# Token numbers folded into the lane one-hots, the routing tables behind the gather numbers, and a smaller store count ahead of the last stage's first gather

## The chip, the cores and the metric

One NeuronCore of one Trainium2 chip. The time is the device time of one launch in microseconds; the kernel before takes 703.35 us (median of three runs, 702.48 to 703.36).

## The reference

Three layers follow one another, all in float32, for a batch of 4 sequences of 576 tokens (2304 tokens) of width 512.

```python
# 1: decayed attention without softmax, 8 heads of width 64
ret = (q @ k.T / 8) * gamma_h ** (i - j) * (i >= j);  x = ret @ v
# 2: experts, one of 8 for each token, chosen along the sequence
logits = x @ w_gate                     # 8 a token
local = sigmoid(x @ w_local)
e = argmax(logits) if s == 0 or local < 0.5 else e_of_the_token_before
out = softmax(logits)[e] * (relu(x @ w1[e]) @ w2[e])     # 512 -> 1024 -> 512
# 3: gated spatial layer
h = relu(x @ w_in);  u, v = halves of h (512 each)
v_n = (v - mean) / sqrt(var + 1e-6)
y = (u * (w_spatial @ v_n + b_spatial)) @ w_out
```

## The kernel before

**Attention** (to about 140 us) works on chunks of 96 tokens, 24 of them in all (NT), and writes each token's row to `x_rows` in DRAM, while the weights of experts 0 and 1 are loaded and split into a high and a low part (fp32r products in three passes stand for one float32 product).

**Routing** (lines 1156 to 1252 on DVE, 672 to 704 on TensorE, 512 to 518 on Pool) gives each token a slot: slots are grouped in tiles of 128, an expert's tokens fill whole tiles, and there are at most 25 tiles (TILES). `r_pos` is the slot number of every token, `r_tile` and `r_lane` its tile and its lane in it. To invert this, i.e. to find for each slot its token, the kernel makes for each chunk t a one-hot matrix of lanes, `r_lanehot[:, t, :]` (96 tokens x 128 lanes), and one of tiles, `r_tilehot` (96 x 26), multiplies the latter with the token numbers on Pool (`r_tiletok`), and adds up 24 products on TensorE: tiles x lanes. DVE copies the sum (`r_slots`), TensorE turns it to lanes x tiles, and DVE casts it into `slot_token`, from which Pool takes the row numbers of its gathers. DVE makes the lane one-hots of chunks 0 to 19 (`NT_DVE`), Pool those of 20 to 23. Between its one-hots and its copy of the sum, DVE works out the small tables: the expert of each tile, when its weights are ready, where they lie (`tile_off`), and the end of every expert (`expert_end`, `half_end`, `live_stores`). Behind the cast it works out the probabilities (`r_prob`), which TensorE turns; slots and probabilities (`lists_sb`) then go through DRAM to be laid out by batch (`slot_of`, `prob_of`).

**Experts** (about 160 to 467 us). Pool gathers tile t of the tokens into `xg[:, t, :]`; DVE copies it to `x_cur` (`x_to`), TensorE turns it (`turn_x`), ScalarE writes its high part `xt_hi` and DVE the rest `xt_lo`, and TensorE multiplies with w1 (`first_product`) and, after the relu and another turn, with w2 (`second_product`). The output is copied by DVE (`y_of`) and stored by ScalarE's queue to `y_slots` (`store_y`). Tiles behind the last one in use do only two products of each group. Pool splits the weights of experts 2 to 7, then the first six pieces of the last stage's.

**Last stage** (from about 467 us). For each batch, Pool gathers the expert outputs from `y_slots` into `y_in` in five row tiles; ScalarE scales them by the probability (`scale`), TensorE turns them (`turn_4`), ScalarE and DVE split them into high and low parts (`x4_hi_of`, `x4_lo_of`), and TensorE computes v (`v_4`), u, the spatial product and the output. For batch 0 all this starts when the experts end.

Order is written out by hand: each engine has its own program, and the counters (semaphores) let it wait for the others. SP's queue holds, in order: b_rows, the store of the lists, their five reloads (`lists_tok`), seven fills of `y_slots` with zero rows, the loads of the experts' weights, those of the last stage, the outputs. Pool's holds: the one-hots, 25 gathers (the landing of each is awaited after the third one behind it is issued; then `x_gathered` is raised), the weight splits, the first gather of the last stage, its five last splits, and the gathers of batches 1 to 3.

Of the kernel before, what the change touches and what calls it, by code (L numbers as in the profile page):

```python
# [24 lines left out]
I32 = mybir.dt.int32  # L25
# [28 lines left out]
def build(nc, q_t, k_t, k_n, v_n, w_gate, w_local, w1, w2, w_in, w_spatial_t, b_spatial, w_out, out,  # L54
# [91 lines left out]
    half_end = place("half_end", [1, E], I32)  # L146
    live_stores = place("live_stores", [1, 1], I32)
# [25 lines left out]
    x_sb = place("x_sb", [C, 2, NC, P + G], F32)  # L173

# [3 lines left out]
    def scratch(name, shape, dtype=F32):  # L178
        return place("r_" + name, shape, dtype)
# [12 lines left out]
    r_before = scratch("before", [C, 1 + NT * E + NT])  # L192

    r_need = scratch("need", [C, E], I32)
    r_tiles = scratch("tiles", [C, E], I32)
    r_end = scratch("end", [C, 1 + E])
# [8 lines left out]
    r_tilehot = scratch("tilehot", [C, NT, TILE_COLS])  # L205
    r_tiletok = scratch("tiletok", [C, NT, TILE_COLS], F32R)
    r_slots = scratch("slots", [TILE_COLS, P])
    NT_DVE = NT - NT // 6
# [4 lines left out]
    cursor[0] = max(cursor[0], rest + 4 * TILES * D)  # L213
# [4 lines left out]
    r_sel = scratch("sel", [C, NT])  # L218

# [7 lines left out]
    ht_hi = place("ht_hi", [P, KF, P], F32R)  # L227
    ht_lo = place("ht_lo", [P, KF, P], F32R)
    y_sb = place("y_sb", [P, D], F32)

# [48 lines left out]
    with ExitStack() as ctx:  # L279
# [40 lines left out]
        tile_tok = sem("tile_tok")  # L320
        tables_ready = sem("tables_ready")
        probs_done = sem("probs_done")
# [159 lines left out]
        def _(pool):  # L482
# [7 lines left out]
            for i in range(B // 2):  # L490
                for half in range(2):
                    for hp in range(HP):
# [5 lines left out]
                        for h in range(2):  # L498
# [33 lines left out]

            with pool.Fori(2, E) as e:
                last = pool.value_load(expert_end[0:1, ds(e - 2, 1)], min_val=1, max_val=TILES + 1)
                half_last = pool.value_load(half_end[0:1, ds(e - 2, 1)], min_val=1, max_val=2 * TILES + 1)
                pool.wait_ge(h_ready, half_last)
                for j in range(NP_E):
                    if j == NP_E // 2:
                        pool.wait_ge(y_ready, last)
                    n = e * NP_E + j  # L540
                    pool.wait_ge(stage_in[j % HP], 16 * (2 * e + j // HP + 1))
                    hi, lo = (w[:, :, j * PIECE:(j + 1) * PIECE][:, ds(e % 2, 1), :].rearrange("p a w -> p (a w)") for w in (w_hi, w_lo))
                    hold(pool)
                    nc.gpsimd.tensor_tensor(hi, stage[:, j % HP, :], zero[:, 0:1].broadcast_to([P, PIECE]), ALU.add).then_inc(hi_done, 1)  # L544
                    pool.wait_ge(hi_done, n + 1 + 2 * NP_E)
                    nc.gpsimd.tensor_tensor(lo, stage[:, j % HP, :], hi.bitcast(F32), ALU.subtract).then_inc(split_done, 1)  # L546
# [51 lines left out]
        def _(pe):  # L598
# [92 lines left out]
            pe.wait_ge(tile_tok, 1)  # L691
            nc.tensor.transpose(ps[0:NT, 6, 0:C], r_pos[:, :], ident[0:C, 0:C])
            for t in range(NT):
                if t < NT_DVE:
                    pe.wait_ge(lane_hot, t + 1)
                else:
                    pe.wait_ge(lane_hot_rest, t + 1 - NT_DVE)
# [38 lines left out]
            def turn_x(t, first=False):  # L736
                pe.wait_ge(x_here, t + 1)
                if not first:
                    pe.wait_ge(xt_lo_done, t)
                for k in range(KD):  # L740
                    mm = nc.tensor.transpose(ps[:, 4, k * P:(k + 1) * P], x_cur[:, k * P:(k + 1) * P], ident[:, :])  # L741
                mm.then_inc(xt_ready, 1)
# [171 lines left out]
        def _(act):  # L914
# [158 lines left out]
        def _(dve):  # L1073
# [9 lines left out]
            dve.wait_ge(consts_in, 16)  # L1083

# [109 lines left out]
            def first_chunk(col):  # L1194
# [27 lines left out]
                            ALU.is_equal).then_inc(slots_split, 1)  # L1222
            for t in range(NT_DVE):
                V.tensor_scalar(r_lanehot[:, t, :], cc("lane_no", C), r_lane[:, t:t + 1], None, ALU.is_equal).then_inc(lane_hot, 1)
            end = r_end[:, 1:1 + E]

            step(V.tensor_tensor(r_done[:, :, :], cc("tile_no", 1)[:, 0:TILES].rearrange("p (t a) -> p t a", a=1).broadcast_to([1, TILES, E]),
# [6 lines left out]
            V.tensor_scalar(half_end[:, :], end[0:1, :], 2.0, 1.0, ALU.mult, ALU.add)  # L1234
# [3 lines left out]
            step(V.tensor_scalar(tile_off[:, :], r_eti[:, :], float(W), None, ALU.mult))  # L1238
# [12 lines left out]
            dve.wait_ge(pe_step, 9)  # L1251
            V.tensor_copy(lists_sb[:, :, :].rearrange("t a p -> t (a p)"), ps[0:NT, 6, 0:2 * C]).then_inc(lists_ready, 1)


            def x_to(t, first=False):
                dve.wait_ge(x_gathered, t + 1)
                if not first:
                    dve.wait_ge(xt_ready, t)
# [19 lines left out]
            x_to(0, True)  # L1278
            xt_lo_of(0)
            x_to(1)  # L1280
            xt_lo_of(1)
# [110 lines left out]
```

## Time and profile before

| | |
|---|---|
| median of three runs | 703.35 us |
| the profiled execution | 706.71 us |
| its span (first to last instruction) | 704.9 us |
| TensorE (PE) matmuls busy | 660.7 us, 94% of the span |
| DVE / ScalarE / Pool busy | 285.3 / 219.6 / 363.4 us |
| granted TensorE clock over the span | 0.973 of full |

All times below are microseconds from the start of the span. PE is TensorE, PEld its weight loads, DVE VectorE, ACT ScalarE, POOL GpSimd, SPq the issuing of transfers on SyncE's queue. A clock of 0.50 is 1.2 GHz, 1.00 is 2.4 GHz.

### The profile page before, as it was taken

The page shows a single profiled execution, that of the slowest core. Times are in us where ns is not written, and L with a number is a line of the kernel's source. Part 1 is how long each engine was busy: PE and PEld are TensorE (multiplying, and loading weights), DVE is VectorE, ACT ScalarE, POOL GpSimd, SP SyncE. Part 2 cuts the span into 40 slices and gives each one's busy share as a digit, 9 for nine tenths or more (in the row PEclk, how much of TensorE's full clock was granted, in tenths as well). Part 3 has the DMA queues.
Part 4 walks back from the last instruction along what each step waited for, and adds up shares of the span by engine and source line. Part 5 has one row for each costly group of instructions (what it writes and reads, how often), then busy time and mean ns, then how long its engine had stood idle before and what let it go on. Part 6 is the DMA issues. An engine that isn't in the chain of part 4 may idle for free.

```text
span 704.9 us, 13528 instructions
## 1 busy us (share of the span) xinstructions
PE 660.7 (94%) x4252; PEld 544.0 (77%) x4253; DVE 285.3 (40%) x598; ACT 219.6 (31%) x504; POOL 363.4 (52%) x226
## 2 busy tenths in 40 slices
PE   3999999936999999999999999979999999999998
PEld 2677777624778888888888888757987998998896
DVE  2666666582313332331233323236363065066031
ACT  1454554501221222222122222244433334244212
POOL 3645664226559999999999978666020020000000
PEclk9999999956999999999999999989999999999999
DMA  9999999107733434444443442342021011100101
GB/s 254 289 269 276 253 272 260 38 17 248 278 111 130 149 131 148 133 144 139 134 149 134 147 135 77 94 129 68 1 67 60 7 33 65 36 0 12 56 1 67
DMA packets 60424, 88.34 MB, mean 125 GB/s; under 512 B 5272, under 2 KB 33592, under 8 KB 60280
## 3 DMA queue, kind: packets, MB, share of 16 engines
q1 hardware_dynamic: 41976, 64.40, 31.3%
q10 hardware_dynamic: 14944, 12.24, 5.3%
q0 software_dynamic: 3472, 11.28, 5.3%
q8 instruction: 20, 0.33, 0.2%
q14 instruction: 12, 0.10, 0.0%
HBM read 71.89 MB, written 17.84 MB: 127 GB/s over the span
## 4 chain that ended last, share of the span: by engine, by line
PE 90%; DVE 3%; DMA 2%; issue 2%; ACT 1%; POOL 1%; SPq 0%; ACTq 0%; DVEq 0%; POOLq 0%
PE ps L726 32%; PE ps L716 25%; PE ps L658 5%; PE ps L617 4%; PE ps L760 3%; PE ps L628 3%; PE ps L723 3%; PE ps L714 2%; PE ps L727 2%; PE ps L717 2%; PE ps L646 2%; PE ps L641 2%; PE ps L741 2%; PE ps L894 1%; DMA x_rows<-x_sb 1%
## 5 line engine op out<-in xcount | busy, mean ns | idle before, releaser
L546 POOL TENSOR_TENSOR w_lo<-stage,w_hi 128x1024 f32 x48 | 115.5, 2406 | 8.0 <-POOL w_hi L544 8.0
L544 POOL TENSOR_TENSOR w_hi<-stage,zero 128x1024 f32 x48 | 92.6, 1929 | 6.1 <-issue 6.1
L716 PE MATMUL ps<-w_lo,w_hi 128*128 128x288 f32 (+2 forms) x268 | 92.3, 344 | 0.0
L500 POOL TENSOR_TENSOR q_blocks<-q_in,consts_sb 64x576 f32<-64x576 f32 x32 | 44.8, 1401 | 56.7 <-PE ps L646 44.7
L726 PE MATMUL ps<-w_lo,xt_hi 128*128 x184 | 73.3, 398 | 0.0
L726 PE MATMUL ps<-w_lo,ht_hi 128*128 x184 | 72.5, 394 | 0.2 <-issue 0.2
L1264 DVE TENSOR_TENSOR xt_lo<-ps,xt_hi 128x512 fp32r<-128x512 f32 x25 | 17.3, 692 | 131.7 <-ACT xt_hi L971 131.7
L716 PE MATMUL ps<-w_hi,w_lo 128*128 128x512 f32 (+2 forms) x201 | 69.2, 344 | 0.0
L716 PE MATMUL ps<-w_hi 128*128 128x512 f32 (+2 forms) x201 | 69.2, 344 | 0.0
L984 ACT CAST ht_hi<-ps 128x512 fp32r<-128x512 f32 x50 | 26.9, 591 | 121.2 <-PE ps L760 121.2
L978 ACT ACTIVATE h_sb<-ps 128x512 f32<-128x512 f32 x50 | 29.6, 597 | 110.4 <-PE ps L727 91.1
L726 PE MATMUL ps<-w_hi,ht_hi 128*128 x161 | 63.2, 392 | 0.0
L726 PE MATMUL ps<-w_hi,ht_lo 128*128 x161 | 62.7, 390 | 0.0
L617 PE MATMUL ps<-q_blocks,k_in 128*96 128x192 f32 x192 | 48.5, 337 | 11.2 <-POOL q_blocks L500 11.2
L726 PE MATMUL ps<-w_hi,xt_lo 128*128 x138 | 55.2, 400 | 0.0
L716 PEld LDWEIGHTS ps<-w_lo,w_hi 128*128 128x128 f32 (+1 forms) x268 | 49.8, 186 | 6.1
L726 PE MATMUL ps<-w_hi,xt_hi 128*128 x138 | 54.5, 395 | 0.0
L1340 DVE TENSOR_TENSOR s_sb<-ps,b_rows 128x576 f32<-128x576 f32 x16 | 12.1, 758 | 100.3 <-PE ps L717 100.3
L658 PE MATMUL ps<-ident_gate,x_turned 128*96 128x137 f32 x192 | 45.9, 321 | 1.7 <-ACT x_sb L941 1.7
L1276 DVE COPY y_sb<-ps 128x512 f32<-128x512 f32 x25 | 17.3, 692 | 72.3 <-PE ps L727 66.9
L569 POOL COPY slot_now<-slot_of 128x5 int32 (+1 forms) x4 | 0.9, 236 | 78.6 <-PE ps L812 78.6
L726 PEld LDWEIGHTS ps<-w_lo,xt_hi 128*128 128x128 f32 x184 | 35.3, 192 | 7.3
(188 smaller groups left out, 1487.1 us busy)
## 6 DMA issues: line engine op xcount, KB each, us to landing
stage<-in_w SPq DMA_DIRECT2D x64, 512.0 KB, 3.6
y_slots<-y_sb ACTq DMA_DIRECT2D x25, 256.0 KB
q_in<-in_q_t SPq DMA_DIRECT2D x16, 288.0 KB, 4.1
kn_in<-in_k_n SPq DMA_DIRECT2D x16, 288.0 KB, 6.2
k_in<-in_k_t SPq DMA_DIRECT2D x16, 288.0 KB, 5.8
v_in<-in_v_n SPq DMA_DIRECT2D x16, 288.0 KB, 7.4
x_rows<-x_sb ACTq DMA_DIRECT2D x16, 288.0 KB, 5.7
out<-out_sb SPq DMA_DIRECT2D x16, 256.0 KB, 2.0
```

Of the source, the lines that this page charges most:

```text
L500: nc.gpsimd.tensor_tensor(q_blocks[d, u, h, :].rearrange("p (c t) -> p c t", c=NC), q_in[d, u, :].rearrange("p (c t) -> p c t", c=NC), q_d ...
L544: nc.gpsimd.tensor_tensor(hi, stage[:, j % HP, :], zero[:, 0:1].broadcast_to([P, PIECE]), ALU.add).then_inc(hi_done, 1)
L546: nc.gpsimd.tensor_tensor(lo, stage[:, j % HP, :], hi.bitcast(F32), ALU.subtract).then_inc(split_done, 1)
L617: nc.tensor.matmul(score_ps[:, k, :], k_in[:, hp, c * C:(c + 1) * C], q_blocks[:, u, :, c * C:(c + 1) * C]).then_inc(scores_ready, 1)
L628: mm = nc.tensor.matmul(state_ps[d, :], k_dec[:, hp % 2, c, d], v_in[:, hp, c, d])
L658: nc.tensor.matmul(turn_ps, x_turned[:, k, :], ident_gate[:, hp, :]).then_inc(turned, 1)
L716: nc.tensor.matmul(to, *p, start=False, stop=False)
L723: nc.tensor.matmul(to, *first, start=True, stop=False)
L726: nc.tensor.matmul(to, *p, start=False, stop=False)
L760: mm = nc.tensor.transpose(ps[:, 2 + half, k * P:(k + 1) * P], h_sb[:, half * BANK + k * P:half * BANK + (k + 1) * P], ident[:, :])
L978: nc.scalar.activation(h_sb[:, half * BANK:(half + 1) * BANK], ps[:, half, :], ACT.Relu).then_inc(h_copied, 1)
L984: nc.scalar.copy(ht_hi[:, 4 * half:4 * half + 4, :].rearrange("p k t -> p (k t)"), ps[:, 2 + half, :]).then_inc(ht_hi_done, 1)
```

## The change

Routing. The token number goes into the lane one-hot as a second operation of the same instruction; Pool makes every third chunk's (`ON_POOL = range(0, NT, 3)`), 8 in all, and DVE 16. The operands of the 24 products change places, so that the sum comes out as lanes x tiles, and DVE casts it straight into `slot_token`. Pool's product, the copy `r_slots` and its transpose are gone. The small tables follow the cast, under a counter of their own (`tables_done`), and so do five small DVE instructions that work out `early_stores`; the tile numbers they start from are copied once at the start of the program (`tile_row`). Some scratch buffers move, since the gathers now write where they lay while they are still read.

```diff
-            pool.wait_ge(slots_split, 2)
-            nc.gpsimd.tensor_tensor(r_tiletok[:, :, :], r_tilehot[:, :, :],
-                                    cc("token_no", C).rearrange("p (t a) -> p t a", a=1).broadcast_to([C, NT, TILE_COLS]),
-                                    ALU.mult).then_inc(tile_tok, 1)
-            for t in range(NT_DVE, NT):
-                nc.gpsimd.tensor_scalar(r_lanehot[:, t, :], cc("lane_no", C), r_lane[:, t:t + 1], None,
-                                        ALU.is_equal).then_inc(lane_hot_rest, 1)
+            pool.wait_ge(slots_split, 1)
+            for t in ON_POOL:
+                nc.gpsimd.tensor_scalar(r_lanehot[:, t, :], cc("lane_no", C), r_lane[:, t:t + 1], cc("token_no", C)[:, t:t + 1],
+                                        ALU.is_equal, ALU.mult).then_inc(lane_hot_rest, 1)
...
-                mm = nc.tensor.matmul(ps[0:TILE_COLS, 2, 0:P], r_tiletok[:, t, :], r_lanehot[:, t, :],
+                mm = nc.tensor.matmul(ps[:, 2, 0:TILE_COLS], r_lanehot[:, t, :], r_tilehot[:, t, :],
                                       start=t == 0, stop=t == NT - 1)
             mm.then_inc(pe_step, 1)
-            pe.wait_ge(routed_code, 5)
-            nc.tensor.transpose(ps[:, 3, 0:TILE_COLS], r_slots[:, :], ident[0:TILE_COLS, 0:TILE_COLS]).then_inc(pe_step, 1)
-            pe.wait_ge(probs_done, 1)
-            nc.tensor.transpose(ps[0:NT, 6, C:2 * C], r_prob[:, :], ident[0:C, 0:C]).then_inc(pe_step, 1)
...
             end = r_end[:, 1:1 + E]
+            dve.wait_ge(pe_step, 7)
+            V.tensor_copy(slot_token[:, :], ps[:, 2, 0:TILES]).then_inc(tables_ready, 1)
...
-            V.tensor_scalar(live_stores[:, :], end[0:1, E - 1:E], 16.0, None, ALU.mult)
...
-            dve.wait_ge(pe_step, 7)
-            V.tensor_copy(r_slots[:, :], ps[0:TILE_COLS, 2, 0:P]).then_inc(routed_code, 1)
-            dve.wait_ge(pe_step, 8)
-            V.tensor_copy(slot_token[:, :], ps[:, 3, 0:TILES]).then_inc(tables_ready, 1)
+            at_last = (E - 1) * NT
+            step(V.scalar_tensor_tensor(out=r_earlyi[:, :], in0=r_before[0:1, at_last + NC:at_last + NC + 1], scalar=float(P - 1),
+                                        in1=r_before[0:1, at_last:at_last + 1], op0=ALU.add, op1=ALU.subtract))
+            step(V.tensor_scalar(r_earlyi[:, :], r_earlyi[:, :], float(P), None, ALU.max))
+            step(V.tensor_scalar(r_earlyi[:, :], r_earlyi[:, :], 7, None, ALU.arith_shift_right))
+            step(V.tensor_tensor(r_early[:, :], r_earlyi[:, :], end[0:1, E - 2:E - 1], ALU.add))
+            V.tensor_scalar(early_stores[:, :], r_early[:, :], 16.0, None, ALU.mult).then_inc(tables_done, 1)
```

The first token tile. TensorE waits for the first gather itself and turns it out of `xg`; DVE's `x_to(0)` is gone. TensorE and Pool wait for `tables_done` before they read the tables. The transpose of the probabilities stands behind the first product of tile 0, and DVE's copy of the lists behind `x_to(1)`.

```diff
-            x_to(0, True)
             xt_lo_of(0)
             x_to(1)
+            dve.wait_ge(pe_step, 8)
+            V.tensor_copy(lists_sb[:, :, :].rearrange("t a p -> t (a p)"), ps[0:NT, 6, 0:2 * C]).then_inc(lists_ready, 1)
             xt_lo_of(1)
...
             turn_x(0, True)
+            pe.wait_ge(tables_done, 1)
             live_end = pe.value_load(expert_end[0:1, E - 1:E], min_val=1, max_val=TILES + 1)
             first_product(0)
+            pe.wait_ge(probs_done, 1)
+            nc.tensor.transpose(ps[0:NT, 6, C:2 * C], r_prob[:, :], ident[0:C, 0:C]).then_inc(pe_step, 1)
             turn_x(1)
```

The last stage. Pool's first gather waits for `early_stores` stores (the tiles of experts 0 to 6 and those that hold batch 0's tokens of expert 7), and Pool scales batch 0's rows itself; ScalarE's five `scale(0, j)` are gone.

```diff
-            live = pool.value_load(live_stores[0:1, 0:1], min_val=16 * E, max_val=16 * TILES)
-            pool.wait_ge(y_stored, live)
+            early = pool.value_load(early_stores[0:1, 0:1], min_val=16 * E, max_val=16 * TILES)
+            pool.wait_ge(y_stored, early)
             hold(pool)
             gather(0)
+            for j in range(NJ):
+                R = ROWS[j]
+                pool.wait_ge(y_here[j], 16)
+                nc.gpsimd.tensor_scalar(y_in[0:R, j, :], y_in[0:R, j, :], prob_of[0:R, j, 0:1], None,
+                                        ALU.mult).then_inc(y_scaled_done, 1)
             pool.wait_ge(y_ready, TILES + 1)
...
-            scale(0, 0)
-            scale(0, 1)
             for j in range(NJ):
                 x4_hi_of(0, j, True)
-                if j + 2 < NJ:
-                    scale(0, j + 2)
```

## Rows read from the trace of the kernel before

**Rows 1.** The page's fourth part: the chain that ended last, by engine.
```profile
PE 90%; DVE 3%; DMA 2%; issue 2%; ACT 1%; POOL 1%; SPq 0%; ACTq 0%; DVEq 0%; POOLq 0%
```

**Rows 2.** Chain of waits, 150 to 167 us: start, duration, what.
```profile
150.54 0.81 DVE r_tilehot L1220
151.35 5.03 DVE r_lanehot L1224 x20
...
156.38 0.28 DVE r_done L1227
...
158.16 0.29 DVE r_slots L1240
...
158.84 0.20 DVE slot_token L1242
...
159.31 1.16 POOL xg L527
...
162.93 0.44 DVE x_cur L1259
...
166.12 0.79 PE ps L723
```

**Rows 3.** Instructions of lines 1224, 517, 513, 531: ns min/median/max, first and last start.
```profile
L1224 DVE TENSOR_SCALAR r_lanehot<-consts_sb,r_lane x20: 270/276/1258, 151.3 to 156.1; 96x128 fp32r<-96x128 f32 x20
...
L517 POOL TENSOR_SCALAR r_lanehot<-consts_sb,r_lane x4: 636/666/807, 152.8 to 154.9; 96x128 fp32r<-96x128 f32 x4
...
L513 POOL TENSOR_TENSOR r_tiletok<-r_tilehot,consts_sb x1: 1342/1342/1342, 151.5 to 151.5; 96x624 fp32r<-96x624 f32 x1
...
L531 POOLq EVENT_SEMAPHORE  x25: 17/17/17, 162.9 to 203.0; - x25
```

**Rows 4.** Groups of Pool's instructions by shape: busy us, mean ns, idle before.
```profile
L544 POOL TENSOR_TENSOR w_hi<-stage,zero 128x1024 f32 x48 | 92.6, 1929 | 6.1 <-issue 6.1
...
L556 POOL TENSOR_TENSOR w_hi<-stage,zero 128x576 fp32r<-128x576 f32 x5 | 5.7, 1146 | 0.0
```

**Rows 5.** Timeline of DVE, 160 to 166 us: start, duration, instruction.
```profile
160.63 0.18 DVE L1250 TENSOR_TENSOR probs_sb<-r_sel,r_sum 96x24 f32<-96x24 f32 x1
...
165.18 0.69 DVE L1264 TENSOR_TENSOR xt_lo<-ps,xt_hi 128x512 fp32r<-128x512 f32 x1 [1.83 <-ACT xt_hi L971]
```

**Rows 6.** Stretches: length, PE busy (count), granted clock, DMA share, GB/s.
```profile
172.00:173.00 1.00, 1.00 (x6) 0.84 0.65 234
...
472.00:473.00 1.00, 1.00 (x6) 0.66 0.00 0
```

**Rows 7.** Chain of waits, 466 to 473 us.
```profile
466.93 0.70 DVE y_sb L1276
...
468.12 1.34 ACT y_in L1010 x2
...
471.31 1.12 PE ps L812 x4
```

**Rows 8.** Timeline of Pool, ScalarE's queue and TensorE, 439 to 470 us.
```profile
439.29 0.35 ACTq L989 DMA_DIRECT2D y_slots<-y_sb  x1
...
452.35 0.18 POOL L569 COPY slot_now<-slot_of 128x5 int32<-128x5 int32 x1
...
463.42 0.99 POOL L577 DMA_INDIRECT y_in<-y_slots,slot_now  x1 [10.88 <-DMA y_slots<-y_sb]
...
468.47 0.90 POOL L577 DMA_INDIRECT y_in<-y_slots,slot_now  x1 [0.30 <-issue]
...
468.90 1.97 PE L812 MATMUL ps<-ident_sb,y_in 128*128 128x128 f32 x8 [2.01 <-ACT y_in L1010]
```

**Rows 9.** Timeline of SP's queue, 161 to 165 us, and TensorE at 190 us.
```profile
161.61 0.37 SPq L444 DMA_DIRECT2D lists<-lists_sb  x1
164.48 1.63 SPq L448 DMA_DIRECT2D lists_tok<-lists  x5
...
190.11 0.13 PEld L786 LDWEIGHTS ps<-ident_sb,lists_tok 20*128 20x128 f32 x1 [0.17 <-issue]
```

More of the change, by code:

```diff
@@ L145, in build @@
     expert_end = place("expert_end", [1, E], I32)
-    half_end = place("half_end", [1, E], I32)
-    live_stores = place("live_stores", [1, 1], I32)
+    half_end = place("half_end", [1, E + 2], I32)
+    early_stores, r_earlyi = half_end[:, E:E + 1], half_end[:, E + 1:E + 2]
+    r_early = place("r_early", [1, 1], F32)
+    tile_row = place("tile_row", [1, TILES], F32)
     r_posi = place("slots_sb", [C, NT], I32)
@@ L204, in build @@
     r_lanehot = scratch("lanehot", [C, NT, P], F32R)
[L205 to L208, printed above, removed]
+    r_tilehot = scratch("tilehot", [C, NT, TILE_COLS], F32R)
+    ON_POOL = range(0, NT, 3)
+    cursor[0] = rest + 4 * TILES * D
+    r_before = scratch("before", [C, 1 + NT * E + NT])
+    r_end = scratch("end", [C, 1 + E])
     r_done = scratch("done", [1, TILES, E])
@@ L211, in build @@
     r_eti = scratch("eti", [1, TILES], I32)
-    cursor[0] = max(cursor[0], rest + 4 * TILES * D)
+    assert cursor[0] <= rest + 4 * (TILES + 1) * D
+    cursor[0] = x_sb_end
     r_hot = scratch("hot", [C, E, NT], F32R)
@@ L218, in build @@
     r_sel = scratch("sel", [C, NT])
+    r_end_of_all = cursor[0]
     cursor[0] = rest
@@ L531, in _ @@
                     pool.sem_inc(x_gathered, 1)
+            pool.wait_ge(tables_done, 1)
+            hold(pool)
             with pool.Fori(2, E) as e:
@@ L736, in turn_x @@
             def turn_x(t, first=False):
-                pe.wait_ge(x_here, t + 1)
-                if not first:
+                if first:
+                    pe.wait_ge(x_gather[0], 16)
+                else:
+                    pe.wait_ge(x_here, t)
                     pe.wait_ge(xt_lo_done, t)
                 for k in range(KD):
-                    mm = nc.tensor.transpose(ps[:, 4, k * P:(k + 1) * P], x_cur[:, k * P:(k + 1) * P], ident[:, :])
+                    x = xg[:, 0, k * P:(k + 1) * P] if first else x_cur[:, k * P:(k + 1) * P]
+                    mm = nc.tensor.transpose(ps[:, 4, k * P:(k + 1) * P], x, ident[:, :])
                 mm.then_inc(xt_ready, 1)
@@ L1221, in _ @@
                             r_tile[:, :].rearrange("p (t a) -> p t a", a=1).broadcast_to([C, NT, TILE_COLS]),
-                            ALU.is_equal).then_inc(slots_split, 1)
-            for t in range(NT_DVE):
-                V.tensor_scalar(r_lanehot[:, t, :], cc("lane_no", C), r_lane[:, t:t + 1], None, ALU.is_equal).then_inc(lane_hot, 1)
+                            ALU.is_equal).then_inc(tile_hot, 1)
+            for t in range(NT):
+                if t not in ON_POOL:
+                    V.tensor_scalar(r_lanehot[:, t, :], cc("lane_no", C), r_lane[:, t:t + 1], cc("token_no", C)[:, t:t + 1],
+                                    ALU.is_equal, ALU.mult).then_inc(lane_hot, 1)
             end = r_end[:, 1:1 + E]
-            step(V.tensor_tensor(r_done[:, :, :], cc("tile_no", 1)[:, 0:TILES].rearrange("p (t a) -> p t a", a=1).broadcast_to([1, TILES, E]),
+            dve.wait_ge(pe_step, 7)
+            V.tensor_copy(slot_token[:, :], ps[:, 2, 0:TILES]).then_inc(tables_ready, 1)
+            step(V.tensor_tensor(r_done[:, :, :], tile_row[:, :].rearrange("p (t a) -> p t a", a=1).broadcast_to([1, TILES, E]),
                                  end[0:1, :].rearrange("p (a e) -> p a e", a=1).broadcast_to([1, TILES, E]), ALU.is_ge))
@@ L1233, in _ @@
             V.tensor_scalar(expert_end[:, :], end[0:1, :], 1.0, None, ALU.add)
[L1234 to L1235 removed]
+            V.tensor_scalar(half_end[:, 0:E], end[0:1, :], 2.0, 1.0, ALU.mult, ALU.add)
             step(V.tensor_copy(r_eti[:, :], r_et[:, :]))
             step(V.tensor_scalar(r_eti[:, :], r_eti[:, :], 1, None, ALU.bitwise_and))
[L1238 to L1242 removed]
+            V.tensor_scalar(tile_off[:, :], r_eti[:, :], float(W), None, ALU.mult)
+            at_last = (E - 1) * NT
[5 more added lines that the diff above has]
+            V.tensor_scalar(early_stores[:, :], r_early[:, :], 16.0, None, ALU.mult).then_inc(tables_done, 1)
             dve.wait_ge(act_step, 1)
@@ L1250, in _, with x_to @@
             V.tensor_tensor(r_prob[:, :], r_sel[:, :], r_sum[:, :], ALU.mult).then_inc(probs_done, 1)
-            dve.wait_ge(pe_step, 9)
-            V.tensor_copy(lists_sb[:, :, :].rearrange("t a p -> t (a p)"), ps[0:NT, 6, 0:2 * C]).then_inc(lists_ready, 1)
-            def x_to(t, first=False):
+            def x_to(t):
                 dve.wait_ge(x_gathered, t + 1)
-                if not first:
-                    dve.wait_ge(xt_ready, t)
+                dve.wait_ge(xt_ready, t)
                 V.tensor_copy(x_cur[:, :].rearrange("p (a d) -> p a d", a=1), xg[:, ds(t, 1), :]).then_inc(x_here, 1)
```

21 lines of the change are left out of this document (14 added, 7 removed).

## The prediction

> **What bounds the kernel now.** I read the chain of waits first: TensorE holds 90% of it [rows 1], so a change that takes no TensorE work away can only pay where TensorE stands still. Two such places matter here. The first is the routing step between attention and the experts [rows 2]: from 151.35 to 166.12 us the chain is DVE one-hots, DVE table steps, the turned slot table, Pool's gather and DVE's copy of the first token tile. The second is the hand-over to the last stage [rows 7]: DVE's copy of the last expert output at 466.93, ScalarE's two scalings at 468.12, and only then TensorE's third group of transposes at 471.31. All else follows in both kernels in the same order, so I forecast the shift of these two places. The profiled execution took 706.71 us around its span of 704.92; the median of the runs is 703.35. I work out differences inside the profiled one and take them from 703.35.
>
> **Part 1, routing.** Before, DVE built 20 lane one-hots in 5.03 us and Pool 4. After the 20, DVE did the tables of tile numbers (156.38 to 158.16: 1.78 us), copied the sum, had it turned, and copied it again; the gather numbers were cast at 158.84 and Pool's first gather ran at 159.31, 0.47 later [rows 2]. Now Pool makes 8 and DVE 16, the sum arrives with slots on the partitions, and the tables come behind it.
>
> DVE: the tile one-hots end at 151.35 as before. The 20 ran from 151.27 to about 156.35 with one of 1258 ns among them; without that one they came every 0.2 us [rows 3] ((156.1 - 152.9)/16). Sixteen take 3.3 us and end near 154.7: not the limit.
>
> Pool: it waited for the tile one-hots (ready 151.35) to start its product with the token numbers, 1342 ns, which is gone; it now starts when the lanes are ready, before DVE's 0.81 us for the tile one-hots [rows 2], at 150.6. Its lane one-hots cost 636 to 807 ns, median 666, with one operation [rows 3]. With a second operation and a second scalar pointer no row of Pool stands. Lower end: the same 0.67. Upper end: Pool's copy of 1024 columns takes 1929 ns and of 576 takes 1146 [rows 4], a line of 1.75 ns a column with 0.14 us ahead; 128 columns would be 0.36, so a pointer and its operation now cost 0.31, and another such pair gives 0.98. I take 0.70, near the row with the same shape. Eight make 5.6 us: 150.6 + 5.6 = 156.2, and 0.3 for a first one held up beside DVE's tile one-hots: 156.5. Ends: 156.0 and 158.8.
>
> TensorE: Pool's last is one-hot 21 of 0 to 23, so three products follow it. A group of four transposes at half clock takes 1.12 [rows 7], 0.28 each as an upper bound; with 0.2 each the sum is complete at 157.1 and DVE casts it there instead of at 158.84: **-1.75** (ends -2.3 and +0.6). Gone with it are the copy of 26x128, the transpose and the second wait. Pool's three instructions between (wait, gather) are the same, so the 0.47 stays.
>
> First token tile: TensorE now waits for the gather itself and turns it out of the gather buffer. DVE's copy (162.93, 0.44) and its hop go: **-0.5**. The release of that copy is Pool's counter, 162.9 [rows 3], 3.6 us after the gather's start, and I take this as the landing.
>
> What is now behind the cast: the tables, 1.78 as before, plus five small ones for the new store count at no more than the cast's 0.20 each: 1.0. The end is 157.3 + 2.8 = 160.1. TensorE reads them once its transposes are issued, at about 161.9, so 1.8 us cover it. Then DVE's probabilities, from 159.04 to 160.81 before [rows 2, 5], 1.8 us: they end at 161.9, and DVE is needed for the low half of the turned tile, at 165.18 before, now 162.9. A cover of 1.0; if Pool's one-hots are slower both ends move together, so the cover stays.
>
> The probabilities' transpose moves behind the first expert product and DVE's copy of both lists with it: from 161.2 to about 172. On SP's queue these are ahead of the lists' store (161.61), their five reloads (164.48), seven fills of zero rows and the loads of expert 2. TensorE asks for the reloaded lists at 190.11 [rows 9], now 187.8. Store 172.4, reloads 175.3, all issued by 177; with a landing of about 3 they are there at 180: 7 us of cover. The extra transpose costs 0.1. Fills and weight loads come 11 us later, away from the first gathers.
>
> TensorE's clock: half (1.2 GHz) through routing, full (2.4 GHz) from 172.3 (granted 0.84 in 172 to 173 [rows 6]), 6.2 us after the first product's start. If it keeps this distance the shift is clean. If it comes at 172.3 all the same, 2.2 us more pass at half clock, of which half is lost: +1.1. If it comes 3.8 after, as in the second place (below), it gives 1.1. I take 0.
>
> **Part 2, the last stage's first gather.** Pool waited until all live stores were done; it issued the five gathers at 463.42 to 469.4 [rows 8]. Now it needs expert 6's end plus the tiles that batch 0 needs of expert 7. The reference's routing of these inputs gives 47 such tokens, of 261: one tile of three, 21 of 23 tiles. The output of tile 20 is stored from 439.29. Pool finishes the weight splits at 452.35, so nothing waits there: gathers from 453 (1.25 us apart) to 459.5. Then Pool scales five tiles, formerly ScalarE's work. 128x512 on Pool by the line above is 1.03, with 0.31 for the pointer 1.34; five are 6.7 and end at 466.2, the first at 461. TensorE is free for its transposes at 466.95, when the last expert product is done (DVE copies it from 466.93). Even at twice that price the third scaled tile is there at 467.5, wanted at 468.9.
>
> So TensorE starts at 466.95 instead of 468.90, and runs the second group without a wait; the third starts after 1.97 [rows 8], at 468.92 instead of 471.31: -2.4. The new limit right behind is ScalarE: its store of the last output (DVE's copy ends 467.63, issue to 468.05) must go before the high half of the turned tile, ready at 468.07; 0.6 and 0.7 later the low half exists, 469.4, still before TensorE's third group is through (470.0). The clock takes part back: half until 472.68 before (0.66 in 472 to 473 [rows 6]), 3.8 us after the restart at 468.90. With that distance it rises at 470.7 and 1.8 us at half clock lie behind the third group instead of 1.4: +0.2. If it rises only at 472.7 it is 3.8: +1.2. I take 0.6: **-1.8**.
>
> Pool's five spatial splits start at 467 instead of 469.4; no cost. One more tiny DVE copy ahead of the first mask, and the transpose above: **+0.1**, ends 0 and 0.3. DVE's last-stage work is unchanged.
>
> Sum: -1.75 - 0.5 - 1.8 + 0.1 = -3.95, 699.4.
>
> **A rule against it.** Rows 3 show both sides of Pool and DVE together: one DVE one-hot took 1258 ns, beside Pool's 1342 ns product, but the 17 beside and after Pool's four one-hots kept their 0.2 us. The Trainium skill ("SBUF — State Buffer", section "Who interferes with whom") says that DVE's tensor_scalar in its two-port modes and a GpSimd instruction exclude each other for a whole instruction. By that rule, the 1258 ns agrees and the 0.2 us beside Pool's one-hots does not show it; it is the mechanism of rival A.
>
> **Rivals.**
> A: the one-hots of the two engines take turns. 151.35 + 8 x 0.67 + 16 x 0.2 = 159.9, the cast at 160.5: +1.7 in place of -1.75, sum -0.5, 702.9. For: the 1258 ns. Against: the spacing beside Pool's one-hots. 0.12.
> B: the clock does not come along at either place (+1.1 and +0.6), or SP's lists are late: 701.1. For: the distance differed between the two rises. 0.13.
> C: the early gather isn't early. Should a later store be what batch 0 waits for, the gathers run as before and Pool's scalings come behind all five: 469.4 + 3 x 1.34 = 473.4 for the third against 471.31: +2.1; sum -0.1, 703.3. Against: the count above. 0.04.
> D, slower: Pool's two-operation one-hot is dear. Each of eight is on the path: from 1.2 us (150.6 + 9.6 = 160.2, cast 160.8: +2.0) the gain of the rest, -2.2, is nearly eaten; the sign changes at 1.23. At 1.5 the cast is at 163.2, +4.4: sum +2.2, 705.6. For: no row of Pool has two operations. Against: one costs 0.67. 0.06.
>
> **How the numbers follow.** The forecast has 0.65. Range 697.4 to 702.6: below, both clocks favourable (-1.1, -0.4) with Pool at 0.67 (-0.5); above, rival B and most of A. What a measurement of this kernel can tell from no change is about 0.2%, 1.4 us: 701.9 to 704.8 is "same". Faster: 0.65, 0.13 and a little of A, 0.79; same: most of A and C, 0.14; slower: D, 0.07.
>
> **What would show it.** DVE's cast of the gather numbers near 157.1, first product near 163.9; one-hots on Pool near 0.7; tables done before 161.9; no idle TensorE at the turned lists. Gathers from 453, five Pool scalings of about 1.3, TensorE's turn with no wait at the last stage. Wrong if Pool's one-hots exceed 1 us, if DVE shows many one-hots over 0.5, or if TensorE waits longer for its first high/low tile of the last stage.

## The result and the profile after

The changed kernel takes 703.09 us (median of 12 runs, 702.44 to 703.89) beside 704.38 for the kernel before on the same chip. The ratio is 0.9976 [0.9965, 0.9988]: 1.7 us faster, where 3.95 had been forecast. The 703.09 lies outside the range of 697.4 to 702.6; put on the 703.35 of before by the ratio it would be 701.7, inside it, so it is the gain that is far too small. The profiled execution took 702.6 us around a span of 700.8. A second series of the same kernel gave 0.9961 [0.9946, 0.9977].

First the chain of waits by engine, the page's fourth part, of the kernel after. It answers to [rows 1].

```profile
PE 93%; DMA 2%; DVE 2%; ACT 1%; issue 1%; POOL 0%; ACTq 0%; DVEq 0%; POOLq 0%
```

TensorE holds 93% instead of 90%: there is less standing still, yet the time hardly fell. So something in TensorE's own work seems to have grown. The chain through routing, after, beside [rows 2] (start, duration, what):

```profile
149.20 0.09 DVE r_lane L1232
...
149.48 1.57 POOL r_lanehot L521
...
151.18 1.59 PE ps L713 x6
...
152.80 0.82 PE ps L713 x3
...
153.63 0.81 PE ps L713 x3
...
154.45 3.15 PE ps L713 x12
...
157.62 0.20 DVE slot_token L1243
...
158.10 3.57 DMA xg<-x_rows,slot_token
...
161.71 1.13 PE ps L755 x4
...
164.42 0.79 PE ps L734
```

From the end of the lanes to the cast it is 157.62 - 149.29 = 8.33 us. Before it was 158.84 - 150.52 = 8.32. The 1.75 us did not come. From the cast to the first product it is 6.80 instead of 7.28, as forecast. The instructions behind it, by line (ns min/median/max, first and last start), after:

```profile
L521 POOL TENSOR_SCALAR r_lanehot<-consts_sb,r_lane x8: 782/834/1556, 149.5 to 155.9; 96x128 fp32r<-96x128 f32 x8
...
L713 PEld LDWEIGHTS ps<-r_tilehot,r_lanehot x24: 285/333/338, 151.1 to 157.1; 96*128 96x128 f32 x24
...
L1239 DVE TENSOR_SCALAR r_lanehot<-consts_sb,r_lane x16: 331/336/427, 150.0 to 154.0; 96x128 fp32r<-96x128 f32 x16
```

and the same load of TensorE before:

```profile
L698 PEld LDWEIGHTS ps<-r_lanehot,r_tiletok x24: 117/119/168, 152.9 to 156.8; 96*26 96x26 f32 x24
```

The sum in gather form has the lane one-hots as its loaded operand: 128 columns instead of 26, 333 ns instead of 119 at the half clock. The 24 products run from 151.18 to 157.59, 0.267 us each, without a gap over 0.03. That looks as if TensorE's loads set the pace, but they don't. In the chain above the groups of products start at 151.18, 152.80, 153.63 and 154.45, each just behind the end of one of Pool's one-hots. Those come 0.8 us apart, with three products for each. The last ones, from the timeline of 156.0 to 156.3 and of 157.1 to 157.5 us, after:

```profile
155.93 0.78 POOL L521 TENSOR_SCALAR r_lanehot<-consts_sb,r_lane 96x128 fp32r<-96x128 f32 x1
...
156.77 0.81 PE L713 MATMUL ps<-r_tilehot,r_lanehot 96*128 96x26 f32 x3
```

Product 21 starts at 156.77, 0.06 us after Pool's last one-hot ends at 156.71. The sum follows Pool from its first product to its last.

The last stage, chain of waits after, beside [rows 7]:

```profile
465.66 0.70 DVE y_sb L1294
...
466.39 0.35 ACTq L1006
...
466.86 0.59 ACT w_hi L1032
...
467.54 0.70 DVE w_lo L1325
...
468.29 0.50 PE ps L725
```

Pool's timeline there, after, beside [rows 8]:

```profile
453.29 0.99 POOL L583 DMA_INDIRECT y_in<-y_slots,slot_now  x1 [1.77 <-DMA y_slots<-y_sb]
...
459.29 7.73 POOL L594 TENSOR_SCALAR y_in<-y_in,prob_of 128x512 f32<-128x512 f32 x5
```

From the last expert output's copy to the first product of the last stage: 2.63 us. In the kernel before it was 5.15, from 466.93 to this product (timeline, before):

```profile
472.08 0.76 PE L714 MATMUL ps<-w_hi 128*128 128x512 f32 x1
```

The store of the output on ScalarE's queue, then the two halves of the turned tile are what stands between, as the prediction said. The expert stage, rows of 22 products that recur once a tile in the chain of waits, before:

```profile
260.13 5.05 PE ps L726 x22
...
272.47 5.05 PE ps L726 x22
```

and after:

```profile
256.88 5.13 PE ps L737 x22
...
269.39 5.13 PE ps L737 x22
```

A tile takes 12.51 us after and 12.34 before, with the same instructions on the same shapes. The prediction has no term for this. The stretches of all kernels below, in us, are from starts in their traces (one execution each): L is the start of the instruction that writes the lanes (it ends 0.17 later, so C is 0.17 more than the 8.33 above); C from there to the cast; F to the first expert product; E to the last output's copy; V to the first product of the last stage; R from there to the end; T the distance of two tiles.

```
                   L      C     F      E      V      R       T
before            150.3  +8.5  +7.3  +300.8  +5.2  +232.8  12.34
null_before       151.8  +8.5  +7.4  +297.4  +6.5  +234.6  12.34
after             149.1  +8.5  +6.8  +301.2  +2.6  +232.5  12.51
after_again       149.7  +8.5  +6.8  +301.6  +2.6  +232.5  12.51
routing_only      149.2  +8.5  +6.8  +301.5  +5.2  +233.9  12.51
gather_only       148.1  +9.2  +7.3  +300.8  +2.6  +232.5  12.51
before_shifted    148.4  +8.5  +7.3  +301.0  +5.2  +233.1  12.51
after_320         149.6  +8.5  +6.9  +297.8  +2.6  +232.6  12.34
after_256         149.9  +8.5  +6.9  +300.7  +2.6  +232.5  12.50
xt_320            152.7  +8.5  +6.8  +297.3  +2.6  +232.5  12.34
xt_448            149.8  +8.5  +6.8  +301.8  +2.6  +232.6  12.52
xt_384            149.6  +8.5  +6.9  +295.9  +2.6  +232.9  12.25
before_384        150.4  +8.5  +7.3  +296.0  +5.2  +233.0  12.25
gather_320        150.9  +9.2  +7.4  +297.8  +2.6  +232.6  12.34
narrow_320        150.2  +8.9  +6.8  +297.0  +2.6  +232.8  12.34
pool6_320         150.8  +6.7  +6.9  +297.2  +2.6  +234.8  12.34
warm6_320         150.2  +6.5  +7.3  +295.3  +2.6  +232.6  12.34
pool6_warm4       150.8  +6.7  +6.9  +296.7  +2.6  +232.6  12.34
warm_all          149.1  +6.7  +7.9  +295.4  +2.6  +232.7  12.34
warm_all_384      150.5  +6.6  +8.5  +293.2  +2.6  +232.6  12.25
```

The two executions of the kernel before, before and null_before, differ by 3.4 us in E though T is the same: 1.6 are a stall near 196 in before's, and 1.4 lie ahead of the first output's copy (23.2 us from the first product against 21.8). So E is best read through T. They differ by 3.1 in V and R too: null_before was at 1.2 GHz for longer there (granted 0.52 in 472 to 476, against 0.91).

### The profile page after: what moved, and what is told of

Its sections match the earlier page's. It is cut to its first block, busy times and chain, and to the rows that moved or that the text cites. A ratio compares the mean times of both kernels' runs of the same rounds, so it can differ in the third digit from the quotient of the medians.

```text
span 700.8 us, 13507 instructions
## 1 busy us (share of the span) xinstructions
PE 663.4 (95%) x4251; PEld 545.7 (78%) x4252; DVE 282.8 (40%) x597; ACT 216.7 (31%) x499; POOL 373.9 (53%) x234
## 4 chain that ended last, share of the span: by engine, by line
PE 93%; DMA 2%; DVE 2%; ACT 1%; issue 1%; POOL 0%; ACTq 0%; DVEq 0%; POOLq 0%
PE ps L737 32%; PE ps L727 25%; PE ps L669 5%; PE ps L628 4%; PE ps L639 3%; PE ps L774 3%; PE ps L734 3%; PE ps L725 2%; PE ps L738 2%; PE ps L728 2%; PE ps L657 2%; PE ps L652 2%; DMA consts_sb<-constants 2%; PE ps L755 2%; PE ps L911 1%; PE ps L829 1%
```

## The experiments

All ratios are to the kernel before, on the same chip, in five rounds, with 95% intervals.

**Noise, and the two halves alone.** The kernel before and the changed kernel once more, unedited; then each part of the change by itself. Part 1 only (routing_only): Pool's five scalings leave, ScalarE's return, the gather waits for all live stores again.

```diff
-            V.tensor_scalar(early_stores[:, :], r_early[:, :], 16.0, None, ALU.mult).then_inc(tables_done, 1)
+            V.tensor_scalar(early_stores[:, :], end[0:1, E - 1:E], 16.0, None, ALU.mult).then_inc(tables_done, 1)
 # Pool's five tensor_scalar(y_in ..., prob_of ...) leave; ScalarE's scale(0, j) are back at their places
```

Part 2 only (gather_only): the kernel before with the early count, worked out by five small DVE instructions ahead of the cast, and Pool's scalings.

> The kernel before, unchanged, for a second trace of it. Two things of its first trace are in question: a gap of TensorE at 24 to 35 us behind the transfers of the attention stage, which the changed kernel's trace lacks (1.2 us of its shorter span), and the expert stage's spacing, 12.34 us a tile, where the changed kernel shows 12.51. Theory P (the spacing belongs to the program): 12.34 again, ratio 1.000. Rival Q (it belongs to the execution or the chip): the spacing may come out at 12.51 here too, or differ from that first trace by some other amount. The attention gap, if chance, is gone or elsewhere.

> The changed kernel, unchanged, beside the one before on the same chip. Theory P: expert tiles 12.51 us apart again, sum of the 24 products done 8.3 us behind the lanes as before, ratio about 0.9976. Rival Q: the spacing is that of the other kernels in this group, and the ratio then near 0.995 or better.

> The changed kernel with the last stage as before: the store count is that of all live tiles, ScalarE scales batch 0, Pool doesn't. My theory now: the routing part alone brings no earlier gather (cast of the gather numbers 8.3 us behind the lanes, as in the kernel before), 0.5 us by the first tile's copy that is gone, some 1 us by an earlier clock: ratio about 0.998; with the spacing of 12.51 us a tile, if it belongs to this program, it is 3.5 us worse, ratio 1.003. The prediction's theory (cast 1.75 earlier): 0.9968. First output product of the last stage about 2.9 us later than in the changed kernel.

> The kernel before with the last stage's part alone: early store count, Pool scales batch 0. The five small DVE instructions for the count stand before the cast here (0.8 us on the path of the routing). Theory: the last stage starts 2.9 us earlier relative to the last expert output, clock not lowered there, expert tiles at 12.34 us if the spacing belongs to the program: -2.9 + 0.8 = -2.1 us, ratio 0.997. The prediction's value for this part, -1.8: 0.9986. If the spacing moves with this small edit too (12.51), ratio 1.002.

Measured: null_before 1.0002 [0.9988, 1.0015]; after_again 0.9961 [0.9946, 0.9977]; routing_only 1.0009 [0.9996, 1.0022]; gather_only 0.9984 [0.9970, 0.9998]. Part 1 gains nothing by itself. Part 2 takes 2.5 us off its place (V 2.6), costs 0.7 ahead of the cast, and yet shows 1.1 us. Both have T = 12.51, though neither changes an instruction of the expert stage. What these two and the change have in common is a few small buffers more ahead of the work buffers, which moves those by 128 bytes.

**The addresses.** The kernel before with nothing but 128 unused bytes in that place; the changed kernel with `r_early` and `tile_row` laid over `slot_of` and `prob_of`, which are written later. That puts the buffer of the turned token tile, xt_hi, at byte 256 of 512 (after_256); with a pad of 64 bytes it lies at 320 (after_320), as in the kernel before. In the change as it stands it lies at 448.

```diff
 # before_shifted
+    place("pad", [P, 32], F32)
     rest = cursor[0]
```
```diff
 # after_320 (after_256: without the pad)
+    cursor[0] = at_slots
     r_early = place("r_early", [1, 1], F32)
+    cursor[0] = at_probs
     tile_row = place("tile_row", [1, TILES], F32)
...
+    place("pad", [P, 16], F32)
     rest = cursor[0]
```

> The kernel before with an unused buffer of 128 bytes a partition ahead of the work buffers (xg, xt_hi, ht_hi and all behind them), so that these lie where they lie in the changed kernel and in both halves of it; not one instruction differs. Theory A (the expert stage's spacing follows these addresses): 12.51 us a tile in place of 12.34, ratio 1.003 to 1.005. Rival I (it follows from the edited programs, e.g. what Pool and DVE do): 12.34, ratio 1.000.

> The changed kernel with its work buffers where they lie in the kernel before: the copied tile numbers and the small float lie inside the buffers of prob_of and slot_of, which are written only later, and 64 unused bytes make up the difference. Instructions are the same. Theory A: 12.34 us a tile, 3.4 us less than the changed kernel over the stage: ratio 0.991 to 0.993. Rival I: 12.51, ratio as the changed kernel, 0.996 to 0.998.

> As the changed kernel, with the work buffers 64 bytes below those of the kernel before (offset 256 in place of 320 in a span of 512 bytes; the changed kernel has 448). Theory A gives no number for a third place: 12.34 if any place but the changed kernel's is good, 12.51 if only the one before's is; another number would mean more than two levels. Rival I: 12.51.

Measured: before_shifted 1.0033 [1.0016, 1.0051], so 128 unused bytes cost 2.3 us. after_320 0.9938 [0.9916, 0.9960], 4.4 us faster than before. after_256 0.9997 [0.9980, 1.0014]. The recurring rows in the chain of before_shifted:

```profile
255.98 5.13 PE ps L727 x22
...
268.49 5.13 PE ps L727 x22
```

and of after_320:

```profile
256.55 5.05 PE ps L745 x22
...
268.89 5.05 PE ps L745 x22
```

Without any other edit the tile goes from 12.34 to 12.51, and with the offset put back in the changed kernel from 12.51 to 12.34. That is the cause of the longer tile shown from both sides. Which buffers it is: xt_320 is after_256 with 64 bytes directly ahead of xt_hi (only xt_hi to y_sb move); xt_384 and xt_448 are after_320 with 64 and 128 bytes there.

```diff
+    place("pad2", [P, 16], F32)     # xt_448: [P, 32]
     xt_hi = place("xt_hi", [P, KD, P], F32R)
```

> after_256 with the 64 bytes of padding put behind the gathered rows, so that only xt_hi, xt_lo, h_sb, ht_hi, ht_lo and y_sb lie where they lie in the kernel before, and the gathered rows, x_cur and all last-stage buffers 64 bytes lower. Theory A1 (the address of the loaded operand, xt and ht, against that of the weights streamed past it sets the spacing): 12.34 us a tile, ratio 0.994. Rival A2 (another of the shifted buffers does): 12.50, ratio as after_256, 1.000.

> The mirror of xt_320: after_320 with 128 unused bytes between the gathered rows and xt_hi, so that only xt_hi to y_sb lie where the changed kernel has them, all other buffers where the kernel before has them. Theory A1 (these buffers' addresses set the spacing): 12.51 us a tile, ratio 0.998 against 0.994 of after_320. Rival A2: 12.34.

> As xt_448 with 64 unused bytes: offset 384 in place of 320 or 448. It tells whether 320 is alone. Theory: no rule is known; of the three places seen one (320) gives 12.34, two (256, 448) 12.50 and 12.51. If the slow places are the rule: 12.50. If each second 64-byte place within a pair counts, 12.34.

Measured: xt_320 0.9950 [0.9931, 0.9969], xt_448 1.0000 [0.9984, 1.0015], xt_384 0.9908 [0.9890, 0.9927]. It is these buffers, the loaded halves of the token tile among them: after_320 against xt_448, 320 against 448 and nothing else, is 4.4 us by the times and 4.0 by E (21 tiles of 0.18 are 3.8). And 320 is not the best: at 384 a tile takes 12.25. The 22 products in its chain:

```profile
255.85 5.01 PE ps L746 x22
...
268.10 5.01 PE ps L746 x22
```

22 products in 5.01, 5.05 and 5.13 us are 0.2277, 0.2295 and 0.2332 each. The kernel before with the same 64 bytes:

> The kernel before with 64 unused bytes ahead of xt_hi, nothing else: offset 384 for the operands that TensorE loads in the expert stage. Theory A1 with the three levels seen (12.25 at 384, 12.34 at 320, 12.50 and 12.51 at 256 and 448): 12.25 us a tile, 1.9 us less over 21 tiles, ratio 0.997. Rival (the effect of 384 needs the changed program): 12.34, 1.000.

Measured: 0.9968 [0.9952, 0.9984], 2.3 us for one unused buffer, as much as the whole change as it stands (1.7 and, in the second series, 2.7).

**Part 2 at its own address.** gather_only with the small buffers laid inside `slot_of`.

> gather_only with its work buffers where the kernel before has them (the two small numbers inside slot_of's buffer). Theory: tiles 12.34 us apart, the last stage's start 2.9 us nearer to the last expert output, the routing 0.8 us longer by the count ahead of the cast: -2.1, ratio 0.997. The prediction's value for the part, -1.8: with the 0.8 it would be 0.9986.

Measured: 0.9959 [0.9947, 0.9972], 2.9 us, with 0.7 for the count ahead of the cast still in it.

**What bounds the routing sum.** narrow_320 is after_320 with the tile one-hots as the loaded operand again (26 columns), a copy and a transpose behind; pool6_320 keeps the gather form, but gives Pool six one-hots, the first of them number 3, so that DVE makes the first.

```diff
 # narrow_320
-                mm = nc.tensor.matmul(ps[:, 2, 0:TILE_COLS], r_lanehot[:, t, :], r_tilehot[:, t, :],
+                mm = nc.tensor.matmul(ps[0:TILE_COLS, 2, 0:P], r_tilehot[:, t, :], r_lanehot[:, t, :],
```
```diff
 # pool6_320
-    ON_POOL = range(0, NT, 3)
+    ON_POOL = range(3, NT, 4)
```

> after_320 with the 24 products as before: tile one-hots (26 columns) are the loaded operand and lane one-hots with the token number the moving one, so the sum has to be copied, turned and cast again (two DVE instructions, one transpose: 0.7 us). Theory W (the 128-column loads make TensorE the bound of the sum: 6.4 us for 24, 0.267 each, from Pool's first one-hot on): here the products take 0.18 each, follow Pool's last one-hot (7.3 us behind the lanes) and the sum is done about 7.8 us behind the lanes instead of 8.3; the cast at 8.5, so the same to 0.2 us later than in after_320. Rival L (Pool's and DVE's one-hots are the bound in both): the sum is complete at the same time in both, the cast 0.7 us later here.

> after_320 with six one-hots on Pool (chunks 3, 7, ... 23) instead of eight (0, 3, ... 21), the others on DVE. Theory W+P (two bounds lie together: TensorE's 24 products at 0.267 us from the first one-hot on, and Pool's one-hots at 0.83 us, the first at 1.5 beside DVE's tile one-hots): TensorE now starts with a DVE one-hot 0.9 us behind the lanes instead of 1.9, the products end 0.9 + 6.4 = 7.3 us behind the lanes, Pool's last at 5.7; cast 7.4 behind the lanes instead of 8.3, a gain of 0.9 us, ratio 0.9925. Rival (Pool alone is the bound): 5.7 + 0.5, cast 6.3 behind. Rival (TensorE alone, wherever it starts): 8.3.

Measured: narrow_320 0.9939 [0.9924, 0.9954], pool6_320 0.9935 [0.9922, 0.9948]. With light loads the cast comes 0.4 us later (C 8.9), between the 0 to 0.2 of theory W and the 0.7 of rival L. Pool is what ends last; the chain of narrow_320:

```profile
152.00 5.83 POOL r_lanehot L530 x7
...
157.88 0.53 PE ps L722 x3
...
159.11 0.20 DVE slot_token L1256
```

The sum is complete 8.0 us after the lanes, against 8.3 with the heavy loads: the loads cost 0.3 us, and Pool's eight one-hots by themselves miss the forecast of 6.6. They end 7.4 us after the lanes in both kernels. With an earlier start and fewer one-hots to wait for, TensorE works through; the chain of pool6_320:

```profile
150.89 0.09 DVE r_lane L1240
...
151.81 0.27 DVE r_lanehot L1247
...
152.21 5.31 PE ps L721 x24
...
157.54 0.20 DVE slot_token L1251
```

Here the same loads, 333 ns each, let 24 products through in 5.31 us, 0.22 each. That is TensorE's own pace, and it is faster than the 0.267 of the changed kernel and of theory W. C falls from 8.5 to 6.7, lower than expected: here is the 1.8 us that the prediction wanted, with another split. But the time stays (0.9935 against 0.9938). By the traces it is paid back in the last stage, where R is 234.8 instead of 232.6. Its stretch, TensorE (length, busy and count, granted clock, DMA share, GB/s), pool6_320:

```profile
464.00:468.00 4.00, 3.75 (x9) 0.50 0.20 53
```

and after:

```profile
463.00:467.00 4.00, 2.30 (x14) 1.00 0.20 70
```

pool6_320 began its last stage at the lower level, 1.2 GHz: the 10 products from 465.05 took 4.14 us, in after 2.29. TensorE had stood still as long in both (V 2.6), so the length of this wait alone doesn't decide the level.

**The clock.** warm6_320 is pool6_320 with 51 unused products (written to a bank nobody reads) in the gaps of the routing step; pool6_warm4 is pool6_320 with 13 at the start of the last stage; warm_all has both, and warm_all_384 puts xt_hi at 384 as well.

```diff
+            def keep(n):
+                for _ in range(n):
+                    nc.tensor.matmul(ps[:, 7, :], w_hi[:, 0, 0:P], w_hi[:, 0, 0:BANK], start=True, stop=True)
 # routing: keep(11), keep(3), keep(17) ahead of waits, keep(16) and keep(4) around turn_x(0)
 # keep(11) and the keep(8) stand behind a wait of their own, for w_hi's splits
 # last stage: keep(8) ahead of the last second_product, keep(5) ahead of v_4(0, 0)
```

> pool6_320 with 51 products added that nothing uses (TensorE, unused PSUM bank, 11, 3, 17, 16 and 4 at the places where it waits in the routing and before the first expert tile), so that its granted clock has no reason to fall. Theory: granted clock 1.00 through 140 to 175 us, the 24 products at 0.13 each, sum done about 0.5 us behind the last one-hot (cast 6.3 behind the lanes), and the first expert product at full speed from the start, 2.6 us saved: together 3.7 us better than pool6_320, ratio 0.987. Rival: the added products stand in the way of each turn and cost as much as the clock gives: ratio 0.992.

> pool6_320 with 13 unused products where TensorE waits around the last expert tile and the first of the last stage (8 and 5). In pool6_320's trace the clock is half from 462.5 to 469 there, in after_320's it is not, and its 1.8 us from the earlier cast do not show in its time. Theory C (the clock took them back): granted clock 1.00 from 456 to 480 us, first v product to the end 232.6 us in place of 234.7, ratio 0.991 to 0.992. Rival (the cast's gain is lost elsewhere, the clock costs nothing): as pool6_320, 0.9935.

> warm6_320 with the same 13 unused products at the last stage too. In warm6_320's trace the clock was full there already, so theory C expects the same typical time, ratio 0.988 to 0.989, with fewer executions above it; the products cost at most 0.3 us if they stand in the way. Rival (they delay the hand-over): 0.990.

> The best of the parts together: warm_all with xt_hi to y_sb at offset 384. If they add up: 12.25 us a tile, 1.9 us less than warm_all, ratio 0.9856. Rival (something else bounds the tile then): 0.988.

Measured: warm6_320 0.9889 [0.9871, 0.9906], pool6_warm4 0.9927 [0.9915, 0.9938], warm_all 0.9883 [0.9868, 0.9899], warm_all_384 0.9852 [0.9827, 0.9877]. In pool6_warm4 the stretch of the last stage is at 2.4 GHz:

```profile
464.00:468.00 4.00, 4.00 (x21) 1.00 0.24 73
```

R is 232.6 against pool6_320's 234.8, as expected there. But by the ratios the gain over pool6_320 is 0.6 us, inside the intervals, so the time misses the 0.991 to 0.992. In routing the loads halve in time, and E falls from 297.2 to 295.3, as the expert stage begins at the full clock. The 3.2 us of warm6_320 against pool6_320 are not all from there: R is 2.1 lower too, though its last stage was not edited. By line, warm6_320:

```profile
L729 PEld LDWEIGHTS ps<-r_tilehot,r_lanehot x24: 186/186/192, 151.7 to 156.3; 96*128 96x128 f32 x24
```

Not all is gain: the unused products behind the sum stand partly in the way of the first turn. From the chain of waits of warm6_320:

```profile
156.59 5.34 PE ps L695 x16
...
163.97 0.50 PE ps L750
...
164.47 2.32 PE ps L753 x10
```

16 of them took 5.34 us, and F is 7.3 in warm6_320 and 7.9 and 8.5 in warm_all and warm_all_384, instead of 6.9. Fewer products there were not tried. warm_all_384 is the fastest version measured: 694.63 us (four runs), by the ratio 10.4 less than before.

## Why the prediction was wrong

**Missed altogether: the address.** "All else follows in both kernels in the same order, so I forecast the shift of these two places." The order did stay, the duration did not. The change adds `r_early` and `tile_row` ahead of the work buffers, drops `live_stores`, and so moves xt_hi from byte 320 of 512 to 448; each tile of 21 then takes 0.17 us more, +3.5 (E 301.2 against after_320's 297.8). This is the step that turns the result: with the offset put back the kernel takes 0.9938, 4.4 us less than before. That this is near the 3.95 forecast is luck: it comes from the last stage, and the routing term stays at nothing there too (C 8.5).

**Pool, -1.75: measured 0.0.** The path was named rightly: Pool's one-hots, then the three products behind them. The sizes were off. Put on the times of before (lanes 1.23 us later), Pool's last one-hot ends at 157.9, where 156.5 was forecast: 0.1 by its start, 0.55 because the first took 1556 ns where 1.0 us had been allowed, and 0.8 because the seven behind it came every 0.81 us (median 834 ns) and not 0.70, inside the bounds 0.67 and 0.98. The three last products took 0.88 and not 0.6, 0.3 more: I had taken their 0.2 from transposes, and never asked what a load of 128 columns costs where there had been 26. Together 1.7. DVE's one-hots were mis-sized as well, 336 ns in place of 276 and 4.4 us for 16 in place of 3.3, but end at 154.5, ahead of Pool. narrow_320 and pool6_320 show the two limits apart: Pool's eight end 7.4 us behind the lanes with light loads too, and TensorE with heavy loads needs 5.3 for all 24. My expectations for these two, with 0.267 a product as TensorE's own pace, had read Pool's pace as that of the loads.

**The rule against it, rival A.** Pool's first one-hot took 1556 ns, with DVE's tile one-hots, an operation with two inputs, running beside it (149.32 to 150.13). The 16 of DVE beside Pool's others came every 0.277 us. The Trainium skill ("SBUF — State Buffer", section "Who interferes with whom") says that a DVE instruction with two inputs in SBUF contends with a Pool instruction that reads there; the 1556 agrees. For the one-hots themselves no turn-taking is seen: 16 x 0.277 = 4.4 us of DVE lie inside the 7.2 of Pool's (149.5 to 156.7). Rival A as priced did not happen, D (Pool from 1.2 us on) neither.

**First token tile, -0.5: right.** F 7.28 to 6.80. The tables and probabilities behind the cast were covered, as said.

**Lists: right.** SP's queue after:

```profile
173.18 0.37 SPq L451 DMA_DIRECT2D lists<-lists_sb  x1
176.62 1.75 SPq L455 DMA_DIRECT2D lists_tok<-lists  x5
```

TensorE turned them at 187.6 without a wait.

**Clock in the expert stage, 0: right within what can be told.** after had 0.82 granted in 169 to 171 and 1.00 in 171 to 173, so the rise came about 5 us behind the first product, 6 before [rows 6]. At equal addresses E differs by 0.1 (before_384 296.0, xt_384 295.9), and two executions of the kernel before differ by 1.4 up to their first output.

**Last stage, -1.8: measured -2.8 between the two traces.** V fell by 2.5 (forecast -2.4 ahead of the clock) and R by 0.3. Gathers came from 453.29 as said, after a wait of 1.8 for the stores that had been put at nothing and cost nothing; Pool's scalings took 1552 ns, not 1.34, inside the doubled price that had been allowed. The limiter behind was named rightly. The mis-sized term is the clock: I took +0.6 back, and it was 1.00 in 463 to 467. It can fall there, as pool6_320 shows, with a V as short. What decides it was not found. Over all traces V and R are 238.0 to 241.1 in the five with the old hand-over, on average 238.9; in the ten with the new one (all but pool6_320, 237.4, and the four with added products) they are 235.1 to 235.6, on average 235.2. That makes -3.7. The +0.1 for small items is within what can't be told.

**The new sum:** 0.0 - 0.5 - 3.7 + 3.5 = -0.7, and measured are -1.7, in the second series -2.7. With these terms the kernels at other places come out within 0.7: after_320 -4.2 (measured -4.4), gather_320 -3.0 with 0.7 for its C (-2.9), before_384 -1.9 (-2.3), xt_384 -6.1 (-6.5), after_256 -0.8 (-0.2), xt_320 -4.2 (-3.5), xt_448 -0.4 (0.0). Those with all work buffers 128 bytes up are all faster than their sum, by 1.0 to 2.4: besides the change, gather_only +0.5 (-1.1), routing_only +3.0 (+0.6) and before_shifted +3.5 (+2.3). The rows point ahead of the routing step: L is 148.1 to 149.7 in their five traces (after, after_again, routing_only, gather_only, before_shifted), and 150.3 to 151.8 in the three of before, null_before and before_384, a mean of 2.0 less. That would close the sum. Part of it is a longer distance between the second and third of the attention stage's stores, 8.2 to 8.9 us in the three and 7.69 in the five; but narrow_320, with its work buffers at the offset of before, shows it too (8.7), and after_320 at the same offset doesn't. One profiled execution of each can't tell an address from chance there, and no run was made for it: this part stays open.

## What to carry to other kernels

When a change adds a buffer, compare a steady stretch of untouched work in both traces before anything else; here 128 bytes cost more than half of what the change earned, and the best offset found earns as much as the change as it stands. When two engines' work interleaves, an unbroken row of busy time on one doesn't show that it sets the pace: compare its starts with the ends of what it waits for, here one Pool one-hot for every three products. A stage that is bound by a chain of small steps may gain more from keeping the clock up than from a step less.

## What had not been expected of the hardware

The spacing of 128x128 by 512 fp32r products changes with the byte at which the buffers of the loaded operand, with two others that moved along, begin: 0.2277 us at 384 of 512, 0.2295 at 320, 0.2332 at 448; the tiles are 12.25, 12.34, 12.51, and at 256 12.50. The loads themselves hardly tell: 186 to 188 ns in all of them. The moving operand of these products, w_hi and w_lo, lies ahead of every edit and kept its bytes in all runs. Not separated are the place of the loaded operand by itself, its distance from the moving one, and h_sb and y_sb, which ScalarE and DVE use and which moved with xt and ht. Loads of 96x128 take 333 ns at the lower clock and 186 at the higher; those of 96x26 take 119 at the lower. A 333 ns load doesn't hold back the next product by as much: 24 in a row took 5.31 us, 0.22 each.
